# Weight parts of the second pair of up tiles prepared on GpSimd during the rank mix

### What does this kernel compute?

```python
attn = softmax(where(same_cluster, q @ k.T / 8, -1e9))      # 2 x 8 heads, 768 x 768, head_dim 64
x    = heads_joined(attn @ v)                               # (2, 768, 512)
xt = x.transpose(0, 2, 1)
h  = xt @ U @ V                                             # U 768 x 32, V 32 x 768
u  = x + h.transpose(0, 2, 1)
ch = np.maximum(u @ w_ch1, 0.0) @ w_ch2                     # w_ch1 512 x 2048, w_ch2 2048 x 512
y  = u + ch
```

### What does the change do?

`sum_A(1)`, VectorE's four sums of weight blocks, moves from the sixth mix step to before the first. GpSimd casts three of the six high parts of pair 1 itself (`first_high_A`), in place of ScalarE, and then subtracts their low parts; these three (S2, S1 and S4) lie in `v_parts`. `place_A` gives the new order in the count. ScalarE casts the first down-weight tile right before the mix loop instead of after up tile 0, and the second one after the second mix step instead of within pair 1, and GpSimd forms their low parts during the mix. TensorE does three down rows, not two, ahead of product 0, and so one fewer later.

```diff
--- before.py
+++ after.py
@@ -368,6 +368,12 @@
         def nth_A2(n):
             return nth_A(NQ, n)
 
+        FIRST_BLOCKS = (1, 2, 5)
+
+        def place_A(q, k):
+
+            return k if q != 1 else (*FIRST_BLOCKS, 0, 3, 4).index(k)
+
         def nth_up(e):
 
             return 2 * plain_before(NQ) + e - BASE if e >= BASE else 2 * plain_before(e // 2) + e % 2
@@ -623,9 +629,19 @@
                 first, n = (2 * k, 2) if plain(q) else PREPARED[k]
                 src = flat(rawA[k][:]).rearrange("p (c n) -> p c n", n=P) if q == 0 else (
                     raw_A(q, k).rearrange("p a c n -> p (a c) n") if plain(q) else A_source(q, k))
-                pool.wait_ge(wA_hi_done, nth_A(q, k + 1))
+                pool.wait_ge(wA_hi_done, nth_A(q, place_A(q, k) + 1))
+                if q == 1 and k == FIRST_BLOCKS[0]:
+                    pool.wait_ge(weighted, NTILE // 2)
                 pool.tensor_tensor(A_blocks(1, first, n), src, A_blocks(0, first, n).bitcast(F32),
                                    ALU.subtract).then_inc(wA_lo_done, 1)
+
+            def first_high_A(k):
+
+                first, n = PREPARED[k]
+                pool.wait_ge(A_summed, SUM_OF[first] + 1)
+                if k == FIRST_BLOCKS[0]:
+                    pool.wait_ge(weighted, NTILE // 2 - NT // 2)
+                pool.tensor_copy(A_blocks(0, first, n), A_source(1, k)).then_inc(wA_hi_done, 1)
 
             def low_A2(n):
                 pool.wait_ge(wA_hi_done, nth_A2(n + 1))
@@ -657,10 +673,15 @@
 
             prepare(0, range(2))
             low_B(0)
-            prepare(1, range(6))
+            for k in FIRST_BLOCKS:
+                first_high_A(k)
+            prepare(1, FIRST_BLOCKS)
+            low_B(1)
+            prepare(1, (0, 3, 4))
             for q in range(1, NQ):
                 few = q + 1 == NQ or plain(q + 1)
-                low_B(2 * q - 1)
+                if q > 1:
+                    low_B(2 * q - 1)
                 prepare(q + 1, range(1 if few else 3))
                 low_B(2 * q)
                 prepare(q + 1, range(1, 2) if few else range(3, 6))
@@ -764,7 +785,7 @@
                         if q > 1:
                             act.wait_ge(product, nth_product(q - 2, 7))
                         else:
-                            act.wait_ge(weighted, NTILE // 2)
+                            act.wait_ge(wA_lo_done, nth_A(1, len(FIRST_BLOCKS)))
                     else:
                         act.wait_ge(product, nth_product(q - 1, (2, 3, 4, 5, 6, 7)[k]))
                 nc.scalar.copy(A_blocks(0, first, n), src).then_inc(wA_hi_done, 1)
@@ -927,6 +948,7 @@
 
 
             take_low(0)
+            high_B(0)
             for i in range(NX):
                 b, c = i // KT, i % KT
                 act.wait_ge(mix_up, i + 1)
@@ -942,16 +964,17 @@
                 nc.scalar.copy(act_hi[:, b, c, :], X_row(b, c)).then_inc(mix_hi, 1)
                 if i + 1 == UP_AT:
                     tile(0, 0)
-                    high_B(0)
+                if i == 1:
+                    high_B(1)
                 if i + 1 == NX - 1:
                     prepare(1, range(1))
 
             tile(0, 1)
             high_T(0, 0)
             high_T(0, 1)
-            prepare(1, range(1, 3))
+            prepare(1, (3,))
             high_T(0, 2)
-            prepare(1, range(3, 6))
+            prepare(1, (4,))
             high_T(0, 3)
             for q in range(1, NQ):
                 few = q + 1 == NQ or plain(q + 1)
@@ -966,7 +989,8 @@
                     prepare(q + 1, range(3, 6))
                 else:
                     keep(q, 0)
-                    high_B(2 * q - 1)
+                    if q > 1:
+                        high_B(2 * q - 1)
                     prepare(q + 1, range(1))
                     high_joined(q, 0)
                     keep(q, 1)
@@ -1333,6 +1357,7 @@
                                             hid_hi[par][:, half].bitcast(F32), ALU.subtract
                                             ).then_inc(gated_lo, 1)
 
+            sum_A(1)
             for i in range(NX):
                 if i + 2 < NX:
                     sum_low(i + 2)
@@ -1341,9 +1366,7 @@
                 nc.vector.tensor_tensor(act_lo[:, b, c, :], X_row(b, c), act_hi[:, b, c, :].bitcast(F32),
                                         ALU.subtract).then_inc(mix_lo, 1)
                 if i + 1 == UP_AT:
-                    sum_A(1)
                     tile(0, 0)
-                if i + 1 == UP_AT:
                     sum_T(0, range(1, 2))
                 if i == UP_AT:
                     sum_T(0, range(2, 3))
@@ -1578,7 +1601,7 @@
                     (S3, lambda low: T_block(low, 0, 1), 6, False, ((product_kept, 2),)),
                     (A22, lambda low: T_block(low, 1, 0), 6, False, ((product_kept, 3),)),
                     (S4, lambda low: act_block(low, b, 1, 1), 7, False, ((block_joined, 2),)))[k]
-                pe.wait_ge(wA_lo_done, nth_A(q, (1, 1, 2, 3, 4, 5, 6)[k]))
+                pe.wait_ge(wA_lo_done, nth_A(q, place_A(q, (0, 0, 1, 2, 3, 4, 5)[k]) + 1))
                 if k < 2 and plain(q - 1):
                     pe.wait_ge(block_lo, 4 * q)
                 elif k < 2:
@@ -1776,7 +1799,7 @@
                         up(2 * q + t, t, q // PAIRS)
                         downs(q - 1, KT * t, KT)
                     continue
-                ahead, lead = 1 if plain(q - 1) and q > 1 else 0, 2 if q == 1 else 0
+                ahead, lead = 1 if plain(q - 1) and q > 1 else 0, 3 if q == 1 else 0
                 downs(q - 1, 0, lead)
                 for k in range(7):
                     multiply(q, k)
```

### What did one profiled run look like?

How to read it: one execution, slowest core, us unless ns; L and a number is a source line. 1 busy time by engine, 2 the same in 40 slices (tenths; PEclk the granted TensorE clock), 3 DMA queues, 4 the chain that set the end, 5 groups by cost and what they waited for, 6 DMA issues and landing times.

```text
span 680.3 us, 13067 instructions
## 1 busy us (share of the span) xinstructions
PE 668.6 (98%) x4330; PEld 620.9 (91%) x4330; DVE 460.3 (68%) x878; ACT 415.6 (61%) x875; POOL 263.5 (39%) x284
## 2 busy tenths in 40 slices
PE   8999999999999999989999999999999999999997
PEld 8899999999999998979999899999999999999996
DVE  7888888888888886884444634534542378867565
ACT  6788787878887786754444334455443446656554
POOL 5554555444445301175555434677754200000000
PEclk9999999999999999989999999999999999999999
DMA  6664445555553331012222221111231122221322
GB/s 162 162 156 123 120 119 128 136 137 136 134 129 93 81 106 32 1 63 63 63 65 75 63 63 62 63 63 64 63 101 38 47 63 62 63 63 62 125 78 93
DMA packets 36239, 59.86 MB, mean 88 GB/s; under 512 B 7968, under 2 KB 14336, under 8 KB 36192
## 3 DMA queue, kind: packets, MB, share of 16 engines
q1 hardware_dynamic: 35968, 59.03, 31.5%
q10 hardware_dynamic: 224, 0.23, 0.1%
HBM read 36.72 MB, written 4.62 MB: 61 GB/s over the span
## 4 chain that ended last, share of the span: by engine, by line
PE 93%; DVE 4%; issue 1%; ACT 1%; POOL 0%; DVEq 0%; ACTq 0%
PE psum L1622 19%; PE psum L1592 14%; PE psum L1557 12%; PE psum L1519 10%; PE psum L1489 10%; PE psum L1501 10%; PE psum L1640 10%; PE psum L1466 3%; PE psum L1528 3%; PE psum L1662 2%; PE psum L1448 1%; DVE x L1295 1%; DVE probs L1295 1%; DVE neg_max L1087 0%; DVE probs_T_lo L1300 0%
## 5 line engine op out<-in xcount | busy, mean ns | idle before, releaser
L1087 DVE TENSOR_REDUCE neg_max<-psum 128x1 f32<-128x768 f32 x96 | 91.5, 954 | 33.3 <-PE psum L1489 32.6
L1098 DVE TENSOR_TENSOR probs_T_lo<-psum,probs_T_hi 128x384 fp32r<-128x384 f32 x192 | 101.1, 544 | 2.6 <-ACT probs_T_hi L714 2.4
L704 ACT ACTIVATE probs<-psum,neg_max 128x768 f32<-128x768 f32 x96 | 87.8, 914 | 1.2 <-DVE neg_max L1087 1.2
L1501 PE MATMUL psum<-identity,probs 128*128 128x128 f32 x576 | 82.9, 277 | 0.7 <-DVE probs_T_lo L1098 0.7
L714 ACT CAST probs_T_hi<-psum 128x384 fp32r<-128x384 f32 x96 | 45.9, 479 | 49.8 <-PE psum L1501 49.5
L1519 PE MATMUL psum<-probs_T_hi,v_parts 128*128 128x256 f32 x288 | 74.6, 296 | 0.5 <-DVE x L1134 0.5
L637 POOL TENSOR_TENSOR k_B<-rawB,q_B 128x512 fp32r<-128x512 f32 x32 | 42.2, 1319 | 79.9 <-ACT q_B L784 79.8
L1519 PE MATMUL psum<-probs_T_lo,v_parts 128*128 128x256 f32 x288 | 70.5, 281 | 0.0
L1501 PEld LDWEIGHTS psum<-identity,probs 128*128 128x128 f32 x576 | 63.6, 141 | 7.1 <-DVE probs_T_lo L1098 2.8
L1489 PE MATMUL psum<-k_A,q_A 128*128 128x512 f32 x192 | 68.8, 361 | 1.1 <-issue 0.6
L1489 PE MATMUL psum<-k_B,q_B 80*128 80x512 f32 x192 | 60.8, 340 | 0.2 <-DVE k_B L1200 0.2
(11 more groups left out here) (214 smaller groups left out, 1844.5 us busy)
## 6 DMA issues: line engine op xcount, KB each, us to landing
rawB<-in_moe_w_ch SPq DMA_DIRECT2D x32, 256.0 KB, 2.7
k_A<-qk_hi SPq DMA_DIRECT2D x30, 192.0 KB, 4.3
rawA<-in_moe_w_ch SPq DMA_DIRECT2D x16, 256.0 KB, 3.1
qk_raw<-in_moe_w_ch SPq DMA_DIRECT2D x16, 256.0 KB, 3.4
rawA<-in_moe_w_in SPq DMA_DIRECT2D x16, 256.0 KB, 3.0
rawB<-in_moe_w_out SPq DMA_DIRECT2D x16, 256.0 KB, 2.7
qk_raw<-in_q SPq DMA_DIRECT2D x16, 192.0 KB, 3.3
v_raw<-in_v SPq DMA_DIRECT2D x16, 192.0 KB, 2.4
```

Of the source, the lines that this page charges most:

```text
L704: nc.scalar.activation(probs[s][:], psum[:, s * 2 * BANK:s * 2 * BANK + S], ACT.Exp, bias=neg_max[:, i % 4:i % 4 + 1], scale=1.0, accum_ou ...
L1087: nc.vector.tensor_reduce(neg_max[:, i % 4:i % 4 + 1], psum[:, s:s + S], AX.X, ALU.max, negate=True).then_inc(maxed, 1)
L1098: nc.vector.tensor_tensor(lo[:, t0:t1, cols], bank(b, (t1 - t0) * P).rearrange("p (t n) -> p t n", n=P), hi[:, t0:t1, cols].bitcast(F32), ...
L1501: last = nc.tensor.transpose(psum[:, at:at + P], probs[i % 2][:, t * P:(t + 1) * P], identity[:])
```

### What were the times without the change?

| what | kernel before |
| --- | --- |
| median of 3 executions | 681.8 us |
| profiled execution: its own time, its span | 682.1 us, 680.3 us |
| busy over the span: PE, PEld, DVE, ACT, POOL | 98%, 91%, 68%, 61%, 39% |
| chain that ended last | PE 93%, DVE 4%, issue 1%, ACT 1% |
| mix: starts of ScalarE's copies out of PSUM, and its idle time before each | 271.94, 274.04, 276.13, 278.23 us: a step takes 2.10 us; 0.17 us idle |
| 269.85 to 286.03 us: PE, DVE, ACT, POOL busy | 16.18, 12.04, 11.26, 0.00 us |
| 286.03 to 300.31 us: the same | 11.76, 12.50, 10.50, 10.21 us |
| the cast of a down-weight tile (`high_B`, ScalarE), here that of 286.62 | 0.61 us |

### What happened to the run time?

Run time stayed within half a per cent, down by 0.3%.

The changed kernel takes 680.52 us (median of 12 executions, 679.51 to 683.12), against 682.7 us for the kernel before in the 12 executions beside it: a ratio of 0.997, with a 95% interval of 0.9956 to 0.9985. By this ratio it is 2.0 us less, 1.0 to 3.0 us. Where a gain in time is given with such an interval, it is worked out from the ratio, and the difference of two medians can lie some tenths of a us beside it.

A forecast was written before the change was run, and what follows sets the result against it. TensorE, busy 98% of the span, was taken to bound the kernel. A 2.6 us price less a 4.9 us ceiling gave -2.3 us; with some slow clock perhaps staying, 1.8 us less was forecast: 680.0 us, range 676.8 to 683.5 us.

The forecast's parts named there:

- at most 4.9 us won at the seam: Seam of the mix and first MLP: ceiling from TensorE's three gaps, 3.2 us, and the slow clock, 1.7 us.
- 2.6 us paid in the mix: In the mix, where GpSimd was idle: block sums 1.2 us, second down-weight cast 0.4 us, slower VectorE work 1 us.
- half a microsecond kept back: At the seam: a little of the slow clock may stay, so 1.8 us less was said where the sum gave 2.3.
- The three waits at the seam would go: TensorE's gaps before product 0 (0.71 us), product 2 (1.80 us) and the fifth down row (0.66 us) would all be filled.
- The slow clock would mostly go: From 302 to 306 us, clock 0.57: work of about 2.3 us at full clock takes 4 us, so 1.7 us lost.
- Product 2 of pair 1 waits for ScalarE's copy of product 0: At the seam: the 1.80 us wait was put down to ScalarE's copy, which ended at 300.20, rather than to GpSimd.
- The copy would come 1.4 us sooner: At the seam: with half the GpSimd subtractions that slowed VectorE's activation differences gone, ScalarE's copy comes some 1.4 us sooner.
- 1.2 for the block sums: In the mix: four sums of 0.42 us just fit VectorE's idle 1.64 us, but run over about 1.2 us beside GpSimd.
- 0.4 for a cast: In the mix: the second down-weight cast, 0.62 us of ScalarE with 0.17 us idle in a step, costs 0.4 us.
- 1.0 for slower VectorE work: In the mix steps after the block sums and cast: slower VectorE work costs about 1 us.

The follow-up runs named there:

- whole change, blocks first on GpSimd: Against the changed kernel, GpSimd prepares the three weight blocks before the first down weight's low half, not after; 680.8 us, ratio 0.9977 to the kernel before.

### Why was the prediction right in size, and where its steps missed?

The forecast was 680.0 us: at most 4.9 us won at the seam, 2.6 us paid in the mix, and half a microsecond kept back, 1.8 us less in all. 680.5 us was measured, 2.0 us under the kernel before. That the total came so near is in part luck: the wins and the price were each nearly the size forecast, but the parts of the price were off both ways and cancelled.

**What the time shows.** The main cause of the small gain is that the change is two changes, of which one wins and the other takes half of it back. With the down weights early and the third down row, but the weight blocks prepared as before, the kernel took 678.6 us, a ratio of 0.9941 (0.9921 to 0.9961). With the weight blocks on GpSimd alone it took 682.1 us, a ratio of 0.9995. From up tile 0 to a down row of pair 2's time the whole change is 4.13 us shorter than before and the first half alone 4.22 us, so the weight blocks add nothing there. Up to up tile 0 the whole change is 2.44 us longer and the first half alone 0.14 us.

**The three waits at the seam would go (3.2 us).** They went but for one part: 0.71 and 0.66 us became nothing, and the wait of 1.80 us before product 2 became 0.55 us. A wait of 0.27 us came new before a later product. Together 2.35 us of 3.17 us.

**The slow clock would mostly go (1.7 us).** It went whole: from 302 to 306 us the granted clock was 0.57, and is 1.00 after the change. The 1.7 us are those of one execution: in the kernel with idle subtractions on GpSimd, behind the same three waits (0.68, 1.88 and 0.65 us), the half-speed stretch ran on beyond 310 us. The half-speed stretch stayed where the blocks alone were moved and the three waits of 0.68, 1.32 and 0.53 us remained, and grew where the third row alone made a wait of 4.74 us (clock 0.50 from 302 to 306 us). A single wait of 1.33 us, with the down weights early and two rows, did not bring it. Waits and clock, 2.35 and 1.7 us, thus make 4.05 of the 4.13 us.

**Product 2 of pair 1 waits for ScalarE's copy of product 0, not for GpSimd as the profile's releaser says.** This held: after the change the copy ends at 301.62 us and the product starts at 301.72 us. With the blocks alone the copy ended 0.10 us before the product too, while GpSimd had been done for 3.0 us.

**The copy would come 1.4 us sooner because half of GpSimd's subtractions are gone from beside VectorE.** The size was near, and the cause was wrong: this step failed. Counted from the start of up tile 0, the copy ended 1.20 us sooner after the change (17.25 against 18.45 us). With all of the block subtractions left where they were, and only the down weights early, it ended 1.19 us sooner and product 2 waited the same 0.55 us; with the block subtractions alone moved it ended only 0.54 us sooner. In the kernel before, ScalarE casts the first down weight (0.61 us, from 286.62 us) right before its copy of the seventh mix step, and GpSimd's low half of it, 2.03 us from 287.31 us, lies in front of its block work and beside VectorE. With that gone from there, VectorE splits up tile 1 from 1.18 us after the first down row's start (294.86 against 293.68 us) instead of 1.88 us (292.92 against 291.04 us), and the rest of the chain follows. That the early down weights do it is shown by the kernel with them and two rows: from the last weighing to the down row of pair 2's time it was 3.56 us shorter than the kernel before, and by the timed ratio it won 2.9 us (1.7 to 4.0). Which of the two down weights carries it was argued from the timelines and not run.

**The price in the mix would be 2.6 us: 1.2 for the block sums, 0.4 for a cast, 1.0 for slower VectorE work.** The sum was near (2.44 us) and its parts were not. The block sums ran over by 0.67 us (the next PSUM sum starts at 272.45 us, against 271.60 us before, in an execution that reached the mix 0.18 us later). ScalarE's cast is in the kernel with the down weights too, where the mix is 0.14 us longer in all. The rest, some 1.8 us, is VectorE held up by GpSimd in the next two steps: its subtraction of 0.19 us took 0.65 and 1.18 us, and TensorE waited 1.02 and 1.01 us for it. So two parts of the price were put too high, at 1.2 and 0.4 us, and one too low, at 1.0 us. That GpSimd's work holds VectorE up was shown by five idle subtractions on GpSimd and no other change: the same instruction took 0.96 us, the low part of a slice 1.80 us instead of 0.95 us, and up tile 0 started 0.92 us later.

**Why the price is not the sum of its halves.** The down weights cost 0.14 us in the mix and the blocks 0.74 us, but both together 2.44 us. The starts of VectorE's PSUM sum, one in each mix step, show where. In us from one to the next:

| kernel | first step, with the block sums where they lead | second | third | fourth |
| --- | --- | --- | --- | --- |
| before | 3.62 | 2.09 | 2.10 | 2.09 |
| down weights and third row | 3.62 | 2.10 | 2.09 | 2.23 |
| weight blocks alone | 3.62 | 2.74 | 2.17 | 2.09 |
| the whole change | 4.29 | 2.79 | 3.16 | 2.10 |
| whole change, blocks first on GpSimd | 3.62 | 2.74 | 3.86 | 2.02 |
| five idle GpSimd subtractions | 3.62 | 2.63 | 2.47 | 2.10 |

GpSimd's subtraction for the first down weight costs nothing where VectorE is idle, and 0.67 us where the block sums fill that idle time. The one for the second down weight, with ScalarE's cast before it, costs 0.13 us where it meets a VectorE instruction that is already under way, and itself takes 2.04 us instead of 1.27 us. In the whole change it starts right behind the block work, 0.13 us before VectorE's small subtraction, which then takes 1.18 us; the step is 1.06 us longer. With the blocks first, both down-weight subtractions lie there, and the step is 1.76 us longer. The timelines thus agree with a price set by which engine's instruction is there first and by how much idle time the step has left (0.41 us in a step of the mix). The amount of GpSimd's work alone does not give it: 6.7 us in the whole change cost 2.44 us, and the five idle subtractions, 6.0 us, cost 0.92 us. A kernel with the same GpSimd work spread over all eight steps, which would test this, was not run.

**VectorE and GpSimd hold each other up.** In the traces VectorE's two-input subtraction took 1.18 us in place of 0.19 us and ended 0.05 us after GpSimd's; GpSimd's took 2.04 us where VectorE was first; and VectorE's reduction out of PSUM took 0.34 to 0.36 us, beside GpSimd or not. The Trainium skill's page "SBUF — State Buffer", under "Who interferes with whom", says that VectorE and GpSimd share a port pair as an exclusive lock, that the order of issue decides which of them blocks, that a VectorE instruction with two SBUF inputs contends with a GpSimd instruction that reads SBUF, and that a reduction never contends on trn2. The trace agrees, by the numbers just given. The same section says that casts can contend in a two-port mode; here the small cast took 0.35 and 0.65 us instead of 0.20 us beside GpSimd.

### What carries over to other kernels?

An engine that is idle beside a tight chain is not free: before moving work there, look at which instructions of the chain it would run beside, and how much idle time a step of that chain has (0.41 us here). Take a change with two parts apart; here one part won 4 us, and the other, which looked like the same idea, gave some 2 us of it back and won nothing. And when the profile names a releaser, look whether another engine's instruction ended at the same time: the wait put down to GpSimd was ScalarE's. A profile is one execution, and its marks can differ from the median: the kernel with idle subtractions on GpSimd lost 2.11 us by its marks and 0.06% by its ratio.

### What did the runs show of the hardware that was not expected?

The same setup code at the start of these kernels met the slow clock in some profiles and not in others. From 10 to 15 us the granted clock was 1.00 in the profiles of the kernel before and after, 0.66 in that with the down weights and the third row, and 0.57 with two rows, where the last weighing came 4.5 us later (271.12 against 266.61 us). That is more than the whole effect studied, and it is why the kernels were compared between marks inside the profiles. In both slow ones TensorE had waited 1.40 and 1.45 us for a DMA (at 11.22 and 11.40 us), and in the kernel with the blocks first on GpSimd 2.13 us (at 12.09 us; clock 0.75); with the blocks alone it waited 0.77 us for the same DMA and the clock stayed at 1.00. With idle subtractions on GpSimd the clock fell at 17 us without such a wait, so a late DMA goes with most of these slow stretches and not with all. The Trainium skill's page "TensorE: Matmul & The Clock Gate", under "What's actually happening", says that the window on which the clock is decided runs freely and does not begin with the kernel; a speed that changes from one profile to the next with the same code agrees with that, but no run here separates it from other causes, such as the late DMA.

The length of the longest wait alone did not tell whether the clock would fall: 1.33 us before product 2 of pair 1 left it at full speed with the down weights early and two rows, and 1.32 us in the same place with the blocks alone, with waits of 0.68 and 0.53 us around it, was followed by half speed.
